# Five tiles' own and former keys joined into one set of transposed scores, and the order of the work around the block change

### What is the reference?

```python
keep = is_sink | ((rel >= 0) & (rel < window))
scores = np.where(keep, scores, -1e9)
a = np.exp(scores - np.max(scores, axis=-1, keepdims=True))
a = a / (np.sum(a, axis=-1, keepdims=True) + 1e-09)
x = np.matmul(a, v)                 # attention, 12 tiles of 128 tokens, 512 wide
h = x @ w_in1;  x = np.maximum(0.01 * h, h) @ w_out1
h = x @ w_in2;  y = (h * (1.0 / (1.0 + np.exp(-h)))) @ w_out2
```

### What does the change do?

In tiles 5 and 8 to 11 VectorE takes the minimum of the (negated) masked own and former scores, a 128 x 128 piece, and ScalarE exponentiates 132 columns instead of 260. TensorE transposes each head once instead of twice, and VectorE, in ScalarE's place, writes pT by multiplying the transposed probabilities with two 0/1 triangles; this stands ahead of low_win in its order. At the block change project(F, 0) moves ahead of the second head's scores, hidden(F + 1, 0) ahead of the next slot's transposes, and low_g from the end of one slot behind the maxima of the next. Where there are no sinks, TensorE no longer waits for its own values. GpSimd makes the triangles with three more constant operations.

```diff
+    def joined(T):
+        return T > TB and has_sinks(T)
...
+        def n_joined(u):
+
+            return sum(joined(i // PAIRS) for i in range(u))
+
+        def wait_pT(eng, u):
+            if joined(u // PAIRS):
+                eng.wait_ge(pT_dve, n_joined(u + 1))
+            else:
+                eng.wait_ge(pT_act, u + 1 - n_joined(u + 1))
...
+        def wait_out(eng, e):
+
+            if has_sinks(e // 2):
+                eng.wait_ge(o_done, sunk(e + 1))
+            else:
+                eng.wait_ge(pv_done, 2 * e + 2)
...
+            const(nc.gpsimd.memset(own_or_former[:, :, :], 1.0))
+            pool.wait_ge(const_step, done[0])
+            const(nc.gpsimd.affine_select(out=own_or_former[:, 0::2, :], in_=own_or_former[:, 0::2, :],
+                                          pattern=[[0, 2], [1, P]], compare_op=ALU.is_ge, fill=0.0, base=0,
+                                          channel_multiplier=-1))
+            const(nc.gpsimd.affine_select(out=own_or_former[:, 1, :], in_=own_or_former[:, 1, :],
+                                          pattern=[[-1, P]], compare_op=ALU.is_gt, fill=0.0, base=0,
+                                          channel_multiplier=1))
...
-                act.wait_ge(s_read, n + 1)
+                if joined(n // H):
+                    act.wait_ge(sm_joined, 2 * n_joined(u) + n % 2 + 1)
+                    W = P + NS
+                else:
+                    act.wait_ge(s_read, n + 1)
...
-                if 2 <= a <= NPAIR + 1 and not turns(F - 1):
+                if 2 <= a <= NPAIR + 1 and not turns(F - 1) and not joined((a - 2) // PAIRS):
                     take_pair(a - 2)
...
-                    if a <= NPAIR:
+                    if a <= NPAIR and not joined((a - 1) // PAIRS):
                         take_pair(a - 1)
                     take_hidden(F + 1)
...
+            def join(n):
+                dve.wait_ge(s_read, n + 1)
+                nc.vector.tensor_tensor(sm[:, n % 2, 0:P], sm[:, n % 2, 0:P], sm[:, n % 2, P + NS:PAN],
+                                        ALU.min).then_inc(sm_joined, 1)
+
+            def part_pair(u):
+
+                k = job["pair", u]
+                if n_joined(u) == 0:
+                    dve.wait_ge(const_step, CONSTS)
+                dve.wait_ge(t_written, k + 1)
+                wait(dve, pv_done, u - 3)
+                first = u // PAIRS % 2
+                nc.vector.tensor_tensor(
+                    pT[:, u % 4, :].rearrange("p (s i n) -> p s i n", s=2, i=2),
+                    t_bank(k)[:, 0:2 * P].rearrange("p (i n) -> p i n", i=2).unsqueeze(1).to_broadcast([P, 2, 2, P]),
+                    own_or_former[:, first:first + 2, :].unsqueeze(2).to_broadcast([P, 2, 2, P]),
+                    ALU.mult).then_inc(pT_dve, 1)
...
-                dve.wait_ge(o_done, e + 1)
+                wait_out(dve, e)
...
                     mask_max(2 * a)
+                    if joined(a // PAIRS):
+                        join(2 * a)
...
                         mask_max(2 * a + 1)
+                        if joined(a // PAIRS):
+                            join(2 * a + 1)
                 for s in wout_in.get(F, ()):
                     low_wout(s)
+                if turns(F - 1):
+                    low_g(F)
                 if not head and not turns(F):
                     low_g(F + 1)
+                if 1 <= a <= NPAIR and joined((a - 1) // PAIRS):
+                    part_pair(a - 1)
                 for s in win_in.get(F, ()):
                     low_win(s)
                 if not head:
                     evacuate(F, 0)
                 if turns(F):
                     evacuate(F, 1)
-                    low_g(F + 1)
...
-                    for s, at in enumerate((0,) if width(u // PAIRS) == P else (0, P + NS)):
+                    one = width(u // PAIRS) == P or joined(u // PAIRS)
+                    for s, at in enumerate((0,) if one else (0, P + NS)):
...
-                if only and u % 2:
-                    pe.wait_ge(pv_done, u + 1)
-                    pe.sem_inc(o_done, 1)
...
+                if turns(F):
+                    project(F, 0)
                 if a < NPAIR:
                     scores(2 * a + 1)
                 if turned:
 
+                    hidden(F + 1, 0)
                     if a <= NPAIR:
                         turn_pair(a - 1)
                     if a in turned_in:
                         weigh_half(turned_in[a])
-                    hidden(F + 1, 0)
                     hidden(F + 1, 1)
                     project(F, 0)
                     project(F, 1)
                     continue
-                project(F, 0)
+                if not turns(F):
+                    project(F, 0)
                 if a <= NPAIR:
```

More of the change, by code:

```diff
@@ L175, in sink_window_attention_two_ffn @@
         ident = sb("ident", [P, P], F32)
+        own_or_former = sb("own_or_former", [P, 3, P], BF16)
         sm = sb("sm", [P, 2, PAN], F32)
@@ L294, in sink_window_attention_two_ffn @@
         t_written = sem("t_written")
-        pT_ready, half_ready = sem("pT_ready"), sem("half_ready")
+        pT_act, pT_dve, half_ready = sem("pT_act"), sem("pT_dve"), sem("half_ready")
+        sm_joined = sem("sm_joined")
         pv_done = sem("pv_done")
@@ L330, in split_in @@
             return [tile for tile, slot in splits if slot == a]
+        def wait_out(eng, e):
[3 more added lines that the diff above has]
+                eng.wait_ge(pv_done, 2 * e + 2)
         def q_splits(c):
             return sum(T != SPLIT for (T, _), _ in splits[:max(c, 0)])
-        FIRST_MASK, CONSTS = 4, 4 + 2 + 1 + 2 + 2 + 2 + 2
+        FIRST_MASK, IDENT, MASKS = 4, 4 + 2 + 1, 4 + 2 + 1 + 2 + 2 + 2 + 2
+        CONSTS = 4 + 2 + 1 + 2 + 2 + 2 + 2 + 3
         def turns(F):
@@ L625, in take_pair @@
                 n = 2 * P if width(u // PAIRS) == P else 4 * P
-                nc.scalar.activation(pT[:, u % 4, 0:n], t_bank(k)[:, 0:n], ACT.Copy).then_inc(pT_ready, 1)
+                nc.scalar.activation(pT[:, u % 4, 0:n], t_bank(k)[:, 0:n], ACT.Copy).then_inc(pT_act, 1)
             def high_win(j):
@@ L801, in mask_max @@
                 if n in (0, H):
-                    dve.wait_ge(const_step, CONSTS if n else FIRST_MASK)
+                    dve.wait_ge(const_step, MASKS if n else FIRST_MASK)
                 dve.wait_ge(s_written, n + 1)
@@ L816, in take_half @@
                 if has_sinks(e // 2):
-                    wait(dve, o_done, e)
+                    wait(dve, o_done, sunk(e))
                     nc.vector.tensor_copy(psT[:, :], bank_[:, 2 * P:3 * P]).then_inc(sink_step, 1)
@@ L943, in stack_sink_values @@
                 elif piece == 1:
-                    dve.wait_ge(const_step, CONSTS)
+                    dve.wait_ge(const_step, IDENT)
                     nc.vector.tensor_reduce(block_of[:, :],
@@ L1098, in taken @@
                     what, i = list(job)[k]
-                    pe.wait_ge(pT_ready if what == "pair" else half_ready, i + 1)
+                    if what == "pair":
+                        wait_pT(pe, i)
+                    else:
+                        pe.wait_ge(half_ready, i + 1)
             def turn_pair(u):
@@ L1105, in turn_pair @@
                 if k == 0:
-                    pe.wait_ge(const_step, CONSTS)
+                    pe.wait_ge(const_step, IDENT)
                 bank_ = t_bank(k)
                 for n in (2 * u, 2 * u + 1):
-                    for s, at in enumerate((0,) if width(u // PAIRS) == P else (0, P + NS)):
+                    one = width(u // PAIRS) == P or joined(u // PAIRS)
+                    for s, at in enumerate((0,) if one else (0, P + NS)):
                         to = s * 2 * P + (n % 2) * P
@@ L1131, in weigh_values @@
                 e = u // 2
-                pe.wait_ge(pT_ready, u + 1)
+                wait_pT(pe, u)
                 if p == 0:
@@ L1197, in project @@
                         pe.wait_ge(s_read, S_TWO)
-                        pe.wait_ge(pT_ready, early("pair"))
+                        pe.wait_ge(pT_act, early("pair"))
                         pe.wait_ge(half_ready, early("half"))
@@ L1225, in strassen @@
                     if q == 0:
-                        pe.wait_ge(pT_ready, NPAIR)
+                        pe.wait_ge(pT_act, NPAIR - n_joined(NPAIR))
+                        pe.wait_ge(pT_dve, n_joined(NPAIR))
                         pe.wait_ge(half_ready, NHALF)
```

### Where does the old version spend its time?

How to read it: one execution, slowest core, us unless ns; L and a number is a source line. 1 busy time by engine, 2 the same in 40 slices (tenths; PEclk the granted TensorE clock), 3 DMA queues, 4 the chain that set the end, 5 groups by cost and what they waited for, 6 DMA issues and landing times.

```text
span 617.3 us, 10239 instructions
## 1 busy us (share of the span) xinstructions
PE 607.4 (98%) x3636; PEld 515.4 (83%) x3636; DVE 346.8 (56%) x734; ACT 318.7 (52%) x685; POOL 128.3 (21%) x177
## 2 busy tenths in 40 slices
PE   9999999999899999999999999999999999999997
PEld 4778888787788888888888888989898999999996
DVE  4864544553245454322586457675777676756562
ACT  5875555555445555422444465454556464635342
POOL 4834422232233233113278000000000000000000
PEclk9999999999999999999999999999999999999999
DMA  8624543544123322221587544344444644345301
GB/s 295 181 82 112 147 137 101 143 124 133 36 53 93 97 69 68 70 69 44 158 283 248 205 141 147 131 149 134 144 137 135 215 128 154 123 160 188 119 1 68
DMA packets 26961, 80.58 MB, mean 131 GB/s; under 512 B 3360, under 2 KB 4512, under 8 KB 26912
## 3 DMA queue, kind: packets, MB, share of 16 engines
q1 hardware_dynamic: 26528, 79.88, 40.8%
q10 hardware_dynamic: 384, 0.07, 0.1%
HBM read 71.54 MB, written 8.39 MB: 129 GB/s over the span
## 4 chain that ended last, share of the span: by engine, by line
PE 97%; DVE 1%; issue 1%; ACT 0%; DVEq 0%; ACTq 0%
PE y_ps L1205 22%; PE y_ps L1261 21%; PE h_ps L1184 18%; PE s_ps L1213 8%; PE h_ps L1213 8%; PE s_ps L1184 4%; PE o_ps L1143 3%; PE t_ps L1213 3%; PE t_ps L1111 3%; PE s_ps L1091 2%; PE y_ps L1053 1%; PE o_ps L1159 1%; PE s_ps L1077 1%; PE t_ps L1121 1%; PE y_ps L1077 1%
## 5 line engine op out<-in xcount | busy, mean ns | idle before, releaser
L1205 PE MATMUL y_ps<-g,wout 128*128 128x512 f32 x576 | 146.7, 395 | 0.6 <-PE o_ps L1143 0.6
L1261 PE MATMUL y_ps<-wout,g 128*128 128x512 f32 x576 | 139.7, 391 | 0.0
L1261 PEld LDWEIGHTS y_ps<-wout,g 128*128 128x128 f32 x576 | 104.8, 188 | 20.4 <-issue 0.4
L1205 PEld LDWEIGHTS y_ps<-g,wout 128*128 128x128 f32 x576 | 104.0, 188 | 20.4 <-issue 1.5
L1184 PE MATMUL h_ps<-x,win 128*128 128x512 f32 x480 | 120.4, 395 | 0.0
L1184 PEld LDWEIGHTS h_ps<-x,win 128*128 128x128 f32 x480 | 87.1, 188 | 16.2
L859 DVE TENSOR_TENSOR wout<-w_raw,wout 128x512 fp32r<-128x512 f32 x82 | 56.8, 692 | 51.1 <-ACT wout L643 51.1
L604 ACT ACTIVATE prob<-sm,neg_max 128x260 f32<-128x260 f32 (+1 forms) x96 | 47.0, 490 | 56.7 <-DVE neg_max L806 56.5
L806 DVE CUSTOM_DVE_ANT_0 sm<-s_ps,mask 128x260 f32<-128x260 f32 (+1 forms) x67 | 27.2, 406 | 57.3 <-PE s_ps L1091 52.4
L864 DVE TENSOR_TENSOR g<-g_f,g 128x512 fp32r<-128x512 f32 x48 | 36.4, 759 | 40.0 <-ACT g L651 40.0
L649 ACT ACTIVATE g_f<-h_ps 128x512 f32<-128x512 f32 x40 | 23.9, 597 | 67.3 <-PE h_ps L1184 67.3
(11 more groups left out here) (140 smaller groups left out, 942.9 us busy)
## 6 DMA issues: line engine op xcount, KB each, us to landing
w_sums<-w_sums SPq DMA_DIRECT2D x32, 640.0 KB, 3.9
w_raw<-w SPq DMA_DIRECT2D x36, 512.0 KB, 3.5
w_raw<-w SPq DMA_DIRECT2D x48, 384.0 KB, 3.1
qk_raw<-qk SPq DMA_DIRECT2D x28, 260.0 KB, 4.3
stage<-w SPq DMA_DIRECT2D x8, 512.0 KB, 5.9
v<-vt SPq DMA_DIRECT2D x12, 256.0 KB, 5.0
y<-qk_raw SPq DMA_DIRECT2D x12, 256.0 KB, 3.8
qk_plain<-qk_first SPq DMA_DIRECT2D x4, 520.0 KB, 4.7
```

What stands on the lines that cost most here:

```text
L1205: ins = mm(y_ps[d][:, :], wout[:, split_slot[split_of[F]], wp, d * P:(d + 1) * P], g[:, gp, F % 2, :], start=(first and wp == HI and gp == ...
L1261: ins = mm(y_ps[d][:, :], g2[:, q % 2, gp, at, d % 2 * P:(d % 2 + 1) * P], wout[:, slot, wp, :], start=(first and wp == HI and gp == HI), ...
```

### What were the times without the change?

| | |
|---|---|
| time, median of 3 runs | 619.6 us (619.51 to 620.01) |
| the profiled execution: time, span | 620.8 us, 617.3 us |
| busy: PE, DVE, ACT, POOL | 607.4 (98%), 346.8 (56%), 318.7 (52%), 128.3 (21%) us |
| granted TensorE clock, mean | 0.999 |
| chain that ended last: PE | 97% |
| PE busy of the 20 us from 140 to 160 us | 19.22 us |
| PE busy of the 10 us from 160 to 170 us | 7.93 us |
| PE busy of the 20 us from 200 to 220 us | 20.00 us |

### Faster or slower?

New time over old: 0.9859, so faster.

The changed kernel took 611.85 us (median of 4 runs, 611.50 to 613.02) against 619.81 us for the kernel before (619.51 to 621.78, 4 runs); the ratio is 0.9859, 95% interval 0.9839 to 0.9879. The spans of the two profiled executions, with a mean clock of 0.999 and 1.00, lie 7.1 us apart (617.3 and 610.2 us).

A forecast was written before the change was run, and what follows sets the result against it. TensorE was taken as the bound. Transposes 4.4 us, block change 1.5 and 0.5 us, less 0.2 us of new waits, gave 6.2 us saved: 613.4 us, range 611.8 to 615.8 us.

The forecast's parts named there:

- TensorE bounds the kernel, so its work and gaps count: Where the change acts: TensorE busy for 98% of the span, its chain of waits holding 97% of it.
- 40 transposes at 0.11 us are 4.4 us: Five tiles of four pairs: two transpose instructions per pair instead of four, 40 fewer on TensorE, saving 4.4 us.
- The block change gives back 1.5 us of the 2.07 us idle in one stretch and 0.5 us of 0.78 us in the one before, 2.0 us: TensorE's lost time: about 1.5 us back between 160 and 170 us, about 0.5 us between 140 and 160 us.
- The join hides behind ScalarE's two activations, 0.2 us of new waits: VectorE's 64x128 subtraction per head, 0.29 us, hides behind ScalarE's two hidden activations; 0.2 us allowed for new waits.
- The parting is done nearly a microsecond before the bank is wanted: VectorE's 512-wide operation per pair, some 0.69 us, about 236.0 to 236.7 us, nearly a microsecond before the next transposes.

### Why was the prediction right in its causes and too small?

The main cause of the outcome is TensorE's own time: halving the transposes of five tiles is worth 4.2 us, and the mended block change 2.6 us by the traces, and more in executions in which the old order also brings the clock down. With every joined head transposed twice, and all else as in the change, the kernel took 616.03 us, 4.18 us over the change's 611.85 us (4.5 us by the ratios to the kernel before). With the new order of the block change but no joining it took 616.16 us, against 620.20 us with neither.

In the two profiles, both at full clock, the gain is 7.1 us of span: 4.4 us less work on TensorE, 2.56 us less idle time at the block change and 0.75 us less up to 140 us, and 0.57 us more at 300 to 320 us. What the runs show beyond that, 8.0 us by the medians and 8.7 us by the ratio, stands in no trace; falls of the clock in some executions of the kernel before are a candidate.

- *TensorE bounds the kernel, so its work and gaps count.* Right. It is busy 98% of the span before and 99% after, although VectorE works 28 us more and ScalarE 14 us less. ScalarE's lost copies and half-width exponentials are not the cause: the kernel with the double transposes is relieved of them too, and still lost 4.18 us of the gain.
- *40 transposes at 0.11 us are 4.4 us.* Right; 4.18 us by the medians, 4.5 us by the ratios, 4.4 us of TensorE's busy time by the two profiles. The price came from a chain of four transposes in 0.44 us; a single one is recorded as 0.27 us, which overlaps the next and would have made 11 us.
- *The block change gives back 1.5 us of the 2.07 us idle in one stretch and 0.5 us of 0.78 us in the one before, 2.0 us.* This is the term that failed, and it was too small in two ways. First, the gaps closed further than forecast, by 2.56 us in the traces (2.85 us of idle TensorE from 140 to 170 us before, 0.29 us after). Second, the prediction priced a gap by its idle length alone and put a fall of the granted clock behind it at nothing; the one profiled execution of the kernel before shows it at full level there. That is not what the old order always does. With only TensorE's waits for its own values dropped and the old order kept, the profiled execution had the clock at 0.50 from about 163 to 166 us, right behind the 1.77 us wait, and half of its 10 executions had a mean clock of 0.997 or less; so had 8 of 25 of the kernel before. With zero matmuls in that gap none of 10 had, and the stretch over the block change was 1.59 us shorter in the profile. In times, the new order's 616.16 us lie 2.2 us below the median of the old order's executions with a mean clock of 0.999 or more (618.40 us) and 4.1 us below that of the others (620.26 us); over all executions that is 4.04 us by the medians and 2.4 us by the ratios, so its average worth is known only roughly. What else makes executions of the same kernel differ isn't traced.
- *The join hides behind ScalarE's two activations, 0.2 us of new waits.* Right as far as joined slots in the new order go: TensorE is busy for all of the 140 us from 160 to 300 us in the profile. With the joining alone, in the old order, the join lengthened the second gap of the block change from 0.29 to 1.33 us, right behind the one of 1.77 us, the mean clock was 0.997 or less in every execution, and the kernel took 617.59 us. So the joining needs the new order: by the medians, each with the dropped waits in it, the joining alone gives 2.5 us, the order alone 4.0 us, both together 8.0 us.
- *The parting is done nearly a microsecond before the bank is wanted.* Wrong, though it cost little. In the same slot after the change it ended at 230.32 us, the weight load of the next transposes had waited 0.41 us for it, and the transposes began at 230.37 us, 0.14 us later behind the matmuls ahead of them than before. The join there took 1.04 us instead of 0.29 us, which set back what followed.
- *Left out:* TensorE's waits for its own values stood in more slots than the one counted; in the trace of the kernel with only these waits dropped they are worth up to 0.8 us between slots 28 and 34, which its runs could not tell (ratio 0.9985, 0.9962 to 1.0007). Left out on the other side: the earlier schedule met GpSimd's weight sums at 310 to 318 us so that TensorE waited 0.57 us for a low part of g, and the lead over the kernel before shrank from 7.9 to 7.1 us there in the profiles.

### What carries over to other kernels?

A gap on TensorE costs more than its length if the clock falls behind it, and one profile may happen not to show this: look at the mean clock of every execution, and value the closing of a gap with the fall that some of them have. A median over executions of both kinds mixes the two prices, so compare those at the same clock. Price small matmuls by the chain, not by their recorded durations. When a change puts more work on VectorE, look first at the one place where TensorE already waits for VectorE, and mend the order there together with the change.

### What was not expected of the hardware?

- An idle wait of 1.77 us on TensorE was followed by a fall of the granted clock from 1.00 to 0.50 in one profiled execution (the old order without the waits for its own values) and not in another (the kernel before); with 1.77 and 1.33 us close together all ten mean clocks were low, 0.993 to 0.997. It came back to 1.00 while TensorE was busy without a gap. The Trainium skill, "TensorE: Matmul & The Clock Gate", section "What's actually happening", names two levels of the clock, half and full, set by how busy the array has been; these traces agree, with stretches at 0.50 and at 1.00, and values between in windows at their borders.
- Matmuls of zeros kept the clock up: with seven of them in the gap the clock stayed at 1.00, and no execution's mean was under 0.999.
- VectorE's operations with both inputs in SBUF could take far longer beside GpSimd's (1.79 us instead of 0.68 for the low part of g, 1.04 us instead of 0.29 for a join); the parting, with one input in PSUM, took 0.676 to 0.692 us in all 20 cases. The Trainium skill, "GPSIMD Engine Reference", section "1. Specifications", says that GpSimd shares its SBUF interfaces with VectorE and that instructions with two SBUF inputs contend; the durations here agree.
- It went by the order of starting in the trace of the changed kernel. The low part of g overlapped a two-input operation of GpSimd by more than 0.1 us 14 times: in the five in which GpSimd had started first it took 0.81 to 1.79 us, in the nine in which VectorE started first or together with it 0.68 to 0.69 us.
